# Softmax of the first three attention tiles: by-head exponentials on ScalarE, shorter warm-up runs on TensorE

### What is the reference?

```python
# attention in chunks of 64 positions: 4 batches, 8 heads, 576 positions, 64 per head
scores = scale * np.matmul(q_c, k_c.transpose(0, 1, 2, 4, 3))
scores = scores - np.max(scores, axis=-1, keepdims=True)
attn = np.exp(scores)
attn = attn / (np.sum(attn, axis=-1, keepdims=True) + 1e-09)
out = np.matmul(attn, v_c)
...
# dense layer: 2304 tokens, 512 -> 2048 -> 512
h = x @ w_in
g = h * np.clip(h + 3.0, 0.0, 6.0) / 6.0
x = g @ w_out
...
# routed layer: 8 experts, each token goes to its best 2, 512 -> 1024 -> 512
top2 = np.argpartition(-noisy_logits, 2, axis=1)[:, :2]
...
out[mask] += top2_w[mask, k, None] * (np.maximum(x[mask] @ w1[e], 0.0) @ w2[e])
```

### What was edited?

For tiles 1 and 2 of the prologue the subtraction and the sum leave VectorE. VectorE finds the maximum of each head and multiplies it by -SCALE; ScalarE then reads the scores from PSUM and makes eight exponentials of 128x64, one for each head, with that value as bias and with the sum accumulated by the instruction. VectorE adds 1e-9, takes the reciprocal and multiplies, as before. Tile 0 goes as before. The copies of the transposed probabilities of tiles 0 and 2 go from ScalarE to VectorE, and that of tile 1 stays on ScalarE. The warm-up runs ahead of the transposes of tiles 1 and 2 go from 16 matmuls to 8. Two small tensors for each of the two tiles are placed in SBUF.

```diff
+        lows = [place(f"lows{t}", [P, 8], F32) for t in range(2)]
+        sums = [place(f"sums{t}", [P, 8], F32) for t in range(2)]
...
+            def exponentials_by_head(t, r, bank):
+
+                act.wait_ge(shifted, t + 1)
+                if t >= 2:
+                    act.wait_ge(probs_ready, t - 1)
+                for n in range(8):
+                    src = ps[:, bank + n // 4, n % 4 * CH:(n % 4 + 1) * CH]
+                    last = nc.scalar.activation(ex[r][:, n, :], src, ACT.Exp, bias=lows[t - 1][:, n:n + 1], scale=SCALE,
+                                                accum_out=sums[t - 1][:, n:n + 1])
+                last.then_inc(exp_done, 1)
...
             exponentials(0, 0)
-            exponentials(1, 1)
-            take_pT(0, PROLOGUE_T)
-            exponentials(2, 0)
+            exponentials_by_head(1, 1, PROLOGUE_BANK[1])
+            exponentials_by_head(2, 0, PROLOGUE_BANK[2])
             x_high(0, 0, 0, PROLOGUE_BANK[0])
             take_pT(1, PROLOGUE_T)
             x_high(1, 0, 1, PROLOGUE_BANK[1])
-            take_pT(2, PROLOGUE_T)
             x_high(2, 0, 2, PROLOGUE_BANK[2])
...
+            def lowest(t, bank):
+
+                dve.wait_ge(scores_ready, t + 1)
+                dve.wait_ge(shifted, t)
+                sc = pair_view(bank, 0, 256).rearrange("p z (n k) -> p z n k", k=CH)
+                nc.vector.tensor_reduce(mx[:].rearrange("p (z n) -> p z n", z=2), sc, AX_X, ALU.max).then_inc(max_known, 1)
+                dve.wait_ge(max_known, t + 1)
+                nc.vector.tensor_scalar(lows[t - 1][:], mx[:], -SCALE, None, ALU.mult).then_inc(shifted, 1)
+
+            def normalise_summed(t, r):
+
+                dve.wait_ge(probs_ready, t)
+                dve.wait_ge(exp_done, t + 1)
+                nc.vector.tensor_scalar(rs2[:], sums[t - 1][:], 1e-9, None, ALU.add).then_inc(softmax_step, 2)
+                dve.wait_ge(softmax_step, 3 * t + 2)
+                nc.vector.reciprocal(rinv[:], rs2[:]).then_inc(softmax_step, 1)
+                dve.wait_ge(softmax_step, 3 * t + 3)
+                dve.wait_ge(probsT_in_psum, t)
+                nc.vector.tensor_tensor(probs[:], ex[r][:], rinv[:].unsqueeze(2).to_broadcast(wide8), ALU.mult).then_inc(probs_ready, 1)
+
+            def take_pT(t, bank):
+                dve.wait_ge(probsT_in_psum, t + 1)
+                nc.vector.tensor_copy(pT[:], pieces(bank)).then_inc(pT_ready, 1)
...
             shift_scores(0, 0, PROLOGUE_BANK[0], first=True)
-            shift_scores(1, 1, PROLOGUE_BANK[1])
+            lowest(1, PROLOGUE_BANK[1])
             normalise(0, 0, first=True)
-            shift_scores(2, 0, PROLOGUE_BANK[2])
-            normalise(1, 1)
-            normalise(2, 0)
+            lowest(2, PROLOGUE_BANK[2])
+            take_pT(0, PROLOGUE_T)
+            normalise_summed(1, 1)
+            normalise_summed(2, 0)
             x_low(0, 0, 0, PROLOGUE_BANK[0])
+            take_pT(2, PROLOGUE_T)
             x_low(1, 0, 1, PROLOGUE_BANK[1])
...
                 if t > 0:
-                    keep_busy(WARM_LONG)
+                    keep_busy(WARM_SHORT)
                     pe.wait_ge(pT_ready, t)
```

### Where does the old version spend its time?

How to read it: one execution, slowest core, us unless ns; L and a number is a source line. 1 busy time by engine, 2 the same in 40 slices (tenths; PEclk the granted TensorE clock), 3 DMA queues, 4 the chain that set the end, 5 groups by cost and what they waited for, 6 DMA issues and landing times.

```text
span 977.2 us, 18451 instructions
## 1 busy us (share of the span) xinstructions
PE 944.3 (97%) x5794; PEld 833.8 (85%) x5795; DVE 531.4 (54%) x948; ACT 328.8 (34%) x461; POOL 491.7 (50%) x715
## 2 busy tenths in 40 slices
PE   6999999999999999999989999999999999999992
PEld 6999999999999999999767888888888888888881
DVE  5555556555555556573765655454545545544437
ACT  2532333243333342332313333333333333333421
POOL 5892000100100200598668889778887787504343
PEclk9999999999999999999999999999999999999996
DMA  8622232442442343664658677665676664448758
GB/s 317 252 101 76 64 121 87 101 138 83 97 146 76 97 119 99 187 196 157 178 167 188 170 183 179 182 182 141 171 182 166 158 170 96 96 91 195 177 150 303
DMA packets 200231, 147.56 MB, mean 151 GB/s; under 512 B 166256, under 2 KB 166256, under 8 KB 200176
## 3 DMA queue, kind: packets, MB, share of 16 engines
q1 hardware_dynamic: 181696, 91.52, 36.6%
q0 software_dynamic: 12288, 44.05, 14.3%
q10 hardware_dynamic: 6192, 11.27, 3.1%
HBM read 65.81 MB, written 40.63 MB: 109 GB/s over the span
## 4 chain that ended last, share of the span: by engine, by line
PE 96%; DVE 2%; issue 1%; DMA 0%; ACT 0%; DVEq 0%; ACTq 0%
PE ps L1389 25%; PE ps L1519 25%; PE ps L1402 21%; PE ps L1416 14%; PE ps L1420 7%; PE ps L1358 1%; PE ps L1337 1%; DVE y_lo L1324 1%; PE ps L1430 1%; PE ps L1366 0%; DMA QKV<-qkv 0%; PE ps L1493 0%; PE ps L1439 0%; PE ps L1345 0%; PE ps L1445 0%
## 5 line engine op out<-in xcount | busy, mean ns | idle before, releaser
L1389 PE MATMUL ps<-W,xg_part 128*128 (+1 forms) x1032 | 251.1, 399 | 4.8 <-DVE xg_part L1030 4.5
L1519 PE MATMUL ps<-W,hT_part 128*128 (+1 forms) x1008 | 241.3, 395 | 0.0
L1389 PEld LDWEIGHTS ps<-W,xg_part 128*128 128x128 f32 x1032 | 195.2, 190 | 52.8 <-issue 6.6
L1519 PEld LDWEIGHTS ps<-W,hT_part 128*128 128x128 f32 x1008 | 189.8, 188 | 44.0
L1402 PE MATMUL ps<-x_part,W 128*128 128x384 f32 x1152 | 221.1, 340 | 0.5 <-DVE x_part L902 0.5
L1402 PEld LDWEIGHTS ps<-x_part,W 128*128 128x128 f32 x1152 | 200.8, 188 | 2.7 <-issue 0.7
L584 POOL TENSOR_TENSOR W<-EXraw,W 128x256 fp32r<-128x256 f32 x224 | 182.4, 844 | 4.7
L547 POOL DMA_INDIRECT routed_x<-x_halves,slot_blk x30 | 29.7, 989 | 296.4 <-DVE slot_blk L985 287.8
L1416 PE MATMUL ps<-g_part,W 128*128 128x384 f32 x768 | 150.5, 338 | 0.0
L1416 PEld LDWEIGHTS ps<-g_part,W 128*128 128x128 f32 x768 | 134.5, 188 | 2.8 <-issue 2.5
L580 POOL TENSOR_SCALAR W<-EXraw 128x256 fp32r<-128x256 f32 x224 | 113.7, 532 | 28.5 <-PE ps L1519 12.8
(11 more groups left out here) (191 smaller groups left out, 727.4 us busy)
## 6 DMA issues: line engine op xcount, KB each, us to landing
EXraw<-in_w POOLq DMA_DIRECT2D x24, 1024.0 KB, 6.0
QKV<-qkv SPq DMA_DIRECT2D x15, 768.0 KB, 4.7
routed_y<-y_sb ACTq DMA_DIRECT2D x43, 256.0 KB, 2.0
routed_y<-zero_tile SPq DMA_DIRECT2D x14, 768.0 KB, 3.8
Wraw<-w_moe SPq DMA_DIRECT2D x16, 512.0 KB, 9.4
EXraw<-in_w SPq DMA_DIRECT2D x8, 1024.0 KB, 5.8
out<-y_lo SPq DMA_DIRECT2D x18, 256.0 KB, 3.7
routed_x<-zero_tile SPq DMA_DIRECT2D x8, 256.0 KB, 2.1
```

Of the source, the lines that this page charges most:

```text
L1389: last = nc.tensor.matmul(dst, a(ha), b(hb), start=(opens and i == 0), stop=(closes and i == n - 1))
L1519: last = nc.tensor.matmul(ps[:, y_bank(g), :], rows[hh][:, n, :], W[hw][:, weights(slot, W1W + n * DM, DM)], start=(n == 0 and k == 0), st ...
```

### How long did it take before?

| | before |
|---|---|
| time, median of 3 runs | 981.63 us (978.58 to 982.52) |
| the profiled execution: its own time | 978.88 us |
| the profiled execution: span | 977.2 us |
| TensorE (PE) busy, share of the span | 944.3 us, 97% |
| VectorE (DVE) busy | 531.4 us, 54% |
| ScalarE (ACT) busy | 328.8 us, 34% |
| GpSimd (POOL) busy | 491.7 us, 50% |
| the chain that ended last, share of PE | 96% |
| first scores matmul starts | 4.65 us |
| first matmul of the dense layer starts | 22.10 us |
| TensorE busy, 30 to 60 us and 60 to 120 us | 30.00 us and 59.95 us |

### What happened to the run time?

About level: a run takes 0.37% less time than it did.

| | before | after |
|---|---|---|
| time, median of 20 runs each | 980.08 us (978.28 to 984.34) | 976.72 us (975.40 to 979.55) |
| ratio of the times | | 0.9963, 95% interval 0.9954 to 0.9973 |
| span of the profiled execution | 977.2 us | 974.1 us |

The kernel is faster by 0.37%, 3.4 us between the medians (2.6 to 4.5 us by the interval).

A forecast was written before the change was run, and what follows sets the result against it. The prediction took TensorE to bound the kernel, busy nearly without a gap after the prologue. Its terms, 0.9 + 0.5 + 0.3 - 0.6, summed to 1.1 us earlier, for a forecast of 980.5 us, range 977.5 to 983.0 us.

The forecast's parts named there:

- the change acts only in the prologue: Whole kernel: the edit acts only in the first 22.10 us, until the dense layer's first matmul.
- the sum of 1.1 us: Prologue: 0.9 + 0.5 + 0.3 - 0.6, the dense layer starting 1.1 us earlier.
- An earlier start is handed on nearly whole: From the dense layer on: TensorE, busy 59.95 us of 60, passes an earlier start to the end nearly whole.
- Half of the two long warm-up runs: Prologue, TensorE: halving runs of 1.82 and 1.00 us takes about 1.4 us off the chain.
- The subtraction that leaves VectorE ahead of tile 0's sum: Prologue, VectorE: tile 1's 0.69 us subtraction goes, a small product replaces it; about 0.3 us gained.
- New waits and the dearer copies: Prologue: copies on VectorE take about 0.1 us more, waits for tiles 0 and 2 show; 0.6 us lost.
- The other side: Prologue, ScalarE: exponentials at 0.63 us each delay the dense layer about 1.7 us, giving 983.3 us; no separate chance given.
- my 2.4 to 3.2 us: Prologue, ScalarE: a tile's eight exponentials at 0.3 to 0.4 us each, ready when VectorE comes for it.

The follow-up runs named there:

- the tenth: The changed kernel with its four small tensors in the 256-byte gap and hT_part alone 128 bytes higher; median 973.88 us, ratio to the kernel before 0.9938.

### Why the prediction had the direction right and the size wrong

**The main cause.** The change shortened the prologue by about 1.4 us (means of nine and five traces, 0.8 to 2.0 us by their scatter) and, by placing four small tensors ahead of other tiles, moved an operand of the expert stage 128 bytes higher in SBUF, which took 3.3 us off that stage. With the four tensors placed and not one instruction changed, the second product of an expert tile (24 matmuls) fell from 5.57 to 5.49 us, the expert stretch from 430.8 to 427.4 us, and the kernel's time by 0.18% (0.05 to 0.31%). With the whole change and the tensors placed last, the product was back at 5.58 us. The same shift cost 0.6 us in the dense layer (435.0 instead of 434.4 us). Together: 1.4 + 3.3 - 0.6 = 4.1 us, where 3.4 us were measured (2.6 to 4.5 us).

**The step that failed.** I argued that the change acts only in the prologue, and summed only there. The placement of the tensors stood in the diff and had no term in the sum. It is the largest term, so the sum of 1.1 us was too small by a factor of three, and the range, drawn around it by the spread of the runs alone, ended at 977.5 us, 0.8 us above the measured median. A smaller part of the miss is no step of the argument: I took the kernel before at 981.63 us, from three runs, and 20 runs put it at 980.08 us. Of the 3.8 us between the forecast of 980.5 us and the measured 976.72 us, this is 1.5 us and the sum that was too small 2.3 us.

**Which tile.** It is hT_part, the transposed hidden rows that TensorE loads as its stationary operand. With hT_part alone put back, in a kernel otherwise as changed, the product took 5.60 us and the experts 431.8 us. With hT_part alone moved by 128 bytes, in a kernel otherwise as before, it took 5.45 us, the experts 426.6 us, and the kernel's time fell by 0.46% (0.29 to 0.64%), as much as by the whole change, which timed beside it gave 0.48% (0.32 to 0.65%). By what mechanism is open: shifts of 0, 32, 64, 128 bytes gave 5.57, 5.60, 5.50, 5.45 us, a shift of all tiles by 256 bytes left the rate as it was (5.58 us), and the gain needs the high and the low part moved together.

**An earlier start is handed on nearly whole: held for the dense layer.** I had argued that TensorE is busy without gaps from there on. The dense layer's length did not depend on when it started: 434.4 to 434.5 us in nine of ten other kernels whose layer tiles stood as before (or 256 bytes off), with starts between 19.88 and 22.12 us, and 434.7 us in the tenth. The stretch from the layer to the experts took 69.7 to 74.4 us, in no order by the start, so single traces don't show whether a microsecond passes through it.

**The size of the prologue's gain: near.** The forecast was 1.1 us. The pair of profiles shows 1.71 us, the means of nine and five traces 1.4 us (21.67 and 20.24 us). The parts in the pair of profiles, which add up to 1.7 us:
- Half of the two long warm-up runs, forecast 0.9 + 0.5 us. In the profiles they shrank by 0.85 and 0.45 us.
- The subtraction that leaves VectorE ahead of tile 0's sum, forecast 0.3 us. The first transpose starts at 10.26 instead of 10.63 us, 0.4 us earlier, although the scores began 0.1 us later.
- New waits and the dearer copies, forecast 0.6 us against. The waits ahead of the products with the values grew from 0.28 to 0.66 us in all, 0.4 us. They contain the dearer copy (692 ns on VectorE, 585 ns on ScalarE), and they showed at tiles 1 and 2, where I had them at tiles 0 and 2. The products themselves took 0.3 us more in all, for which I had no term.
- What I did not have: TensorE turned fast earlier in this pair, at 14.17 instead of 16.83 us by the trace's entries of the granted clock. The second transposes took 0.44 instead of 0.85 us and the eight warm-up matmuls behind them 0.45 instead of 0.76 us, 0.7 us together. This varies from one execution to the next: with the prologue unedited the clock rose at 13.5 to 16.9 us and the layer started at 20.88 to 22.27 us.

A second profile of the changed kernel had its rise at 16.03 us and its second transposes at 0.85 us, as before the change, and there the layer started at 20.90 us, 1.2 us earlier than in the kernel before. So with a late rise on both sides the gain is near the sum of 1.1 us, and by these two profiles the other half microsecond of the pair came with the clock. Whether the change makes the fast rate come earlier or these traces had luck, five traces against nine don't settle.

**The other side: its premise was wrong.** The forecast's rival was a dense layer that starts 1.7 us later (983.3 us). It needed each exponential of one head to cost the 0.63 us of a whole tile. A head takes 325 ns, and eight follow each other every 0.29 us, so a tile takes 2.4 us, the lower end of my 2.4 to 3.2 us. ScalarE was done with the third tile at 13.5 us, and VectorE waited for it only 0.2 us.

**What the exponentials by head bring.** With the copies shared between ScalarE and VectorE and the warm-up runs short, but without the exponentials by head, the layer started at 20.88 us, inside the spread but later than four of the five starts with them. That is one trace, so their gain is likely and not shown. The shared copies alone brought nothing that shows (20.88 against 20.92 us with the short runs alone).

### What carries over to other kernels?

A tensor placed ahead of others is a change to every kernel stage whose tiles it moves: when a diff allocates, look at what stands behind it, and compare the rates of stages that the diff doesn't touch before explaining a small difference. Where matmuls fill the span, trying a few positions for a stationary operand is cheap; moving one tile by 128 bytes gave 0.46% here, as much as the whole change. And an effect of one or two microseconds in the first 20 us needs several traces, since the moment at which TensorE turns fast moves by as much.

### What did the runs show of the hardware?

The place of an SBUF tile changes how fast TensorE works through matmuls that load it: 24 matmuls took 5.45 to 5.60 us (227 to 233 ns each) by positions that differ by 32 to 256 bytes, and within a kernel the figure repeated to 0.01 us from tile to tile. The loss sits in single matmuls: in the kernel before they start 228 to 241 ns apart, in a pattern that returns after every seven, and at the best place all but the first start 227 ns apart. The Trainium skill, "SBUF — State Buffer", section Operand start alignment, asks only that an operand starts at a multiple of its element size, and says that this is about legality and that its runs timed nothing; every position here meets it, and they still differ by 2.8%. No run here tells why.

In the prologue a 128-column warm-up matmul took 0.106 us (0.85 / 8) and later 0.056 us (0.45 / 8), a factor of two as between the levels of 1.2 and 2.4 GHz, while the granted clock in the windows of the kernel before reads 1.00 throughout, below in the third column from the right (the columns are the window, its length, the busy time of PE, PEld, DVE, ACT and POOL, the granted clock, the DMA share and GB/s):

```profile
12.00:14.00 2.00, 2.00 (x43) 1.69 (x41) 1.90 (x4) 1.17 (x3) 1.96 (x3) 1.00 1.05 426
14.00:16.00 2.00, 2.00 (x18) 2.00 (x17) 1.43 (x3) 0.28 (x1) 2.00 (x5) 1.00 1.04 414
16.00:18.00 2.00, 2.00 (x48) 1.76 (x47) 1.48 (x2) 0.81 (x2) 1.92 (x5) 1.00 0.52 213
```

The trace has no entry of the granted clock before 16.83 us, where it rises to full, and the view shows 1.00 where there is no entry. So in these 20 us the rate has to be read from the durations. The Trainium skill, "TensorE: Matmul & The Clock Gate", section "Part 1: The HAM clock gate", says that the engine is slow from idle and fast once busy, and that the same kernel runs a different number of its first matmuls slow in different executions. The traces agree: with the prologue of the kernel before unedited, the run of 16 matmuls after 13.6 us took 1.00, 1.58, 1.62 or 1.82 us.
